# Block attention on four quarters of the array, with each unit's value products joined to the next unit's score products

## The chip, the cores and the metric

The kernel runs on one core of a Trainium2 chip. The metric is the time of one execution on the device in microseconds (us). Three executions of the kernel before took 1776.12, 1776.87 and 1779.88 us, so the median is 1776.87 us.

## The reference, cut to what matters

Attention runs inside chunks of 64 positions, in float32, over 8 batches and 8 heads of 576 positions with 64 features. Its output feeds two feed-forward networks in turn, each applied to all 4608 tokens of 512 features.

```python
scores = scale * np.matmul(q_c, k_c.transpose(0, 1, 2, 4, 3))     # 9 chunks of 64x64 for each batch and head
scores = scores - np.max(scores, axis=-1, keepdims=True)
attn = np.exp(scores); attn = attn / (np.sum(attn, axis=-1, keepdims=True) + 1e-09)
out = np.matmul(attn, v_c)
h = np.maximum(x @ w_in, 0.0);  x = h * h @ w_out                 # 512 -> 2048 -> 512
g = x @ w_gate;  out = (g * sigmoid(g) * (x @ w_val)) @ w_out2    # 512 -> 1536 -> 512
```

## The kernel before, in words

The tokens are cut into nine tiles of 512: eight with the first 512 positions of one batch each, and one with the 64 positions that are left of all eight batches. The attention of one tile is four units; a unit is one pair of heads, so 8 chunks for each of 2 heads, that is 16 score products and 16 value products of 64x64x64 in plain float32. The wide products of the networks are 128x128 by 512 columns, three for each block, because every operand is held as a high and a low part.

The first network (lines 506 to 608) runs a tile as 32 places: `ROW` lists them, alternately a hidden block ("H", 12 wide products, `hidden`) and an output block ("O", 12 wide products, `output1`). The attention of the next tile is hung behind these places. `behind(place)` returns the parts of a unit that belong behind a place: place 2 + 6c + (0, 2, 3 or 6) for the unit c = 0 to 3, for TURN_QK, SCORE, TURN_PROBS and WEIGH. On TensorE only SCORE and WEIGH have work: `score` (line 474) behind places 4, 10, 16, 22, and `weigh` (line 498) behind places 8, 14, 20, 26. The waits of such a visit (`before_score`, `before_weigh`) stand ahead of the last quarter of the wide products of its place. The tile 0's own attention runs ahead of everything, with variants of its own (`turn_probs_ahead`, lines 586 to 604); the last tile's network has no attention behind it. So 8 tiles with 8 visits each are hung behind places.

Within a visit the product of head 0 uses rows 0 to 63 and columns 0 to 63 of the array (partitions 0 to 63 of the operands and of the result), and the product of head 1 uses rows 64 to 127 and columns 64 to 127. Two of the array's four quarters are used, alternately. `score_bank` and `result_bank` are two banks of PSUM.

The other engines work through the same places. Behind an H place ScalarE does `relu_square` (line 718) and VectorE `square_cut` (line 915). Behind SCORE VectorE does `shift` (line 877: maximum, subtraction), ScalarE `exps` (line 702), VectorE `normalize` (line 887). Behind TURN_PROBS VectorE does eight small transposes (`turn_probs`, line 898), behind WEIGH ScalarE evacuates the result (`evac_x`, line 712) and VectorE its low part (`cut_x`, line 909), behind TURN_QK VectorE transposes q and k (`turn_qk`, line 868). The order on each engine is the order written; `behind` gives it by unit. SyncE issues the loads of q and k (line 277, 282) and v (line 295), in the order that `serve` writes, two units ahead for q and k and one for v, each with a wait for the buffer's last reader. GpSimd cuts the weights meanwhile. The second network (from line 611) has no attention in it.

Of the kernel before, what the change touches and what calls it, by code (L numbers as in the profile page):

```python
# [23 lines left out]
F32 = mybir.dt.float32  # L24
F32R = mybir.dt.float32r
ACT = mybir.ActivationFunctionType
ALU = mybir.AluOpType
# [5 lines left out]
def chunk_attention_two_ffn(nc, q, k, v, w_in, w_out1, w_gate, w_val, w_out2, out):  # L33
# [74 lines left out]
    with ctx:  # L108
# [63 lines left out]

        acc = [ctx.enter_context(nc.psum_tensor(f"acc{i}", [P, COLS], F32)) for i in range(4)]
        hb = [ctx.enter_context(nc.psum_tensor(f"hb{i}", [P, COLS], F32)) for i in range(2)]
        ab = [ctx.enter_context(nc.psum_tensor(f"ab{i}", [P, COLS], F32)) for i in range(2)]
        score_bank, result_bank = ab
        turn_bank = acc[0]
# [88 lines left out]
        def _(sp):  # L266
# [19 lines left out]
            def load_v(n, place, c):  # L286
                if not isinstance(n, int) or n >= 2:
                    sp.wait_ge(attn, n - 1)
                for h2 in range(2):
                    head, rows = 2 * c + h2, vn[half(h2), c % 2, :].rearrange("r (g d) -> r g d", d=D)  # L290
                    if place is not None:
                        src = of_tile(v)[place[0], place[1], head].rearrange("(g r) d -> r g d", r=CHUNK)
                    else:
                        src = left(v)[head].rearrange("b r d -> r b d")
                    sp.dma_start(rows, src).then_inc(v_loaded[c % 2], 32)  # L295

# [161 lines left out]
        def _(pe):  # L458
# [80 lines left out]
            def tile1(t, p, more):  # L539
                for place, (kind, f) in enumerate(ROW):  # L540
                    if f >= F1 and not more:
                        continue
                    parts = behind(place) if more else []

                    def before_last():
                        for c, part in parts:
                            if part == SCORE:
                                before_score(UNITS * (t + 1) + c)
                            elif part == WEIGH:
                                before_weigh(UNITS * (t + 1) + c, c)  # L550

                    if kind == "H":
                        hidden(t, p, f, before_last)
                    else:
                        output1(t, f, before_last)
                    for c, part in parts:
                        n = UNITS * (t + 1) + c
                        if part == SCORE:
                            score(n)
                        elif part == WEIGH:  # L560
                            weigh(n, c)
# [10 lines left out]
            keep_warm(34)  # L572
            before_score(0)
            score(0)
# [11 lines left out]
            for n in range(UNITS):  # L586
                if n + 1 < UNITS:
                    before_score(n + 1)
                    score(n + 1)
# [7 lines left out]
                before_weigh(n, n)  # L597
                weigh(n, n)
                if n > 0:
# [95 lines left out]
        def _(act):  # L695
# [15 lines left out]

            def evac_x(n, b, c, stores):
# [3 lines left out]
                nc.scalar.activation(x[:, b, 0, c, :], result_bank[:, :], ACT.Copy).then_inc(x_hi, 1)  # L716

# [9 lines left out]
            def tile1(j, p, more):  # L727
                t = 2 * j + p
                for place, (kind, f) in enumerate(ROW):
                    if kind == "H" and (f < F1 or more):  # L730
                        relu_square(t, f)
                    for c, part in behind(place) if more else []:
                        n = UNITS * (t + 1) + c
                        if part == SCORE:
                            exps(n, PROB)
                        elif part == WEIGH:
                            evac_x(n, 1 - p, c, j + p)
                for c in range(0, DC, 2 if more else 1):
# [12 lines left out]
            for n in range(UNITS):  # L751
                evac_pt_ahead(n)
                if n + 1 < UNITS:
                    exps(n + 1, PROB_AHEAD[(n + 1) % 2])
                evac_x(n, 0, n, 0)
            for f in range(LAG):
# [97 lines left out]
        def _(dve):  # L854
# [22 lines left out]
            def shift(n, prob):  # L877
                dve.wait_ge(scores, n + 1)
                nc.vector.tensor_reduce(top[:, :], groups(score_bank), AX.X, ALU.max).then_inc(sm_max, 1)
# [5 lines left out]
                nc.vector.tensor_tensor(groups(prob), groups(score_bank), spread(top), ALU.subtract).then_inc(sm_shift, 1)  # L885

# [21 lines left out]

            def cut_x(n, b, c):
                dve.wait_ge(x_hi, n + 1)  # L910
                nc.vector.tensor_tensor(x[:, b, 1, c, :], result_bank[:, :], f32(x[:, b, 0, c, :]),
                                        ALU.subtract).then_inc(x_lo, 1)
# [10 lines left out]
            def tile1(t, p, more):  # L923
                for place, (kind, f) in enumerate(ROW):
                    if kind == "H" and (f < F1 or more):
                        square_cut(t, f)
                    for c, part in behind(place) if more else []:
# [3 lines left out]
                        elif part == SCORE:  # L931
                            shift(n, PROB)
                            normalize(n, PROB)
                        elif part == TURN_PROBS:
# [16 lines left out]
            turn_qk(0, 0)  # L951
            shift(0, PROB_AHEAD[0])
            for n in range(UNITS):
# [3 lines left out]
                if n > 0:  # L957
                    cut_x(n - 1, 0, n - 1)
                if n + 1 < UNITS:
                    shift(n + 1, PROB_AHEAD[(n + 1) % 2])  # L960
            cut_x(UNITS - 1, 0, UNITS - 1)
            for f in range(LAG):
# [158 lines left out]
```

## Time and profile before

| | |
|---|---|
| median of three executions | 1776.87 us |
| profiled execution | 1777.41 us |
| its span from the first instruction to the last | 1775.3 us |
| TensorE products busy | 1724.9 us, 97% |
| VectorE / ScalarE / GpSimd busy | 992.5 / 430.9 / 483.9 us |
| score products (L477), 36 visits | 43.8 us |
| value products (L501), 36 visits | 41.3 us |

The busy times are those of the profile's first part and of its groups of instructions. A busy share is an average over the span; what a visit costs is read below from the starts of the wide products around it. The profile lists every float32 product as two MATMULs and two LDWEIGHTS, so the 16 products of a visit are 32 rows.

### The profile page before, as it was taken

How to read it: one execution, taken by the hardware profiler on the slowest of the kernel's cores; microseconds unless marked ns; L12 is line 12 of the kernel's file. 1: busy time of each engine (PE TensorE's matmuls, PEld its weight loads, DVE VectorE, ACT ScalarE, POOL GpSimd, SP SyncE). 2: the span in 40 equal slices, each digit the busy share in tenths (PEclk: the TensorE clock that was granted, in tenths of full speed). 3: DMA queues.
4: the chain of work that ended last, by engine and by line, in shares of the span. 5: the costliest groups of instructions: out<-in, count | busy, mean ns of one | idle time of the engine just before them, and what ended most of it. 6: DMA issues, size and time to landing. Idle time of an engine off the chain costs nothing.

```text
span 1775.3 us, 27141 instructions
## 1 busy us (share of the span) xinstructions
PE 1724.9 (97%) x9576; PEld 1411.4 (80%) x9576; DVE 992.5 (56%) x1514; ACT 430.9 (24%) x696; POOL 483.9 (27%) x718
## 2 busy tenths in 40 slices
PE   6899999999999999999999999999999999999997
PEld 5678888888888888888888878877887788778875
DVE  5874756666475646465433455564556555555551
ACT  1222222222222222222222221132123212232121
POOL 5976766776677000000410010001000100000001
PEclk8999999999999999999999999999999999999999
DMA  8433434343343222120505465525543455435521
GB/s 177 132 93 112 109 111 106 92 133 96 110 113 110 50 52 44 42 43 1 202 27 146 123 219 145 153 78 189 157 147 103 161 149 155 130 90 152 146 73 40
DMA packets 266411, 200.13 MB, mean 113 GB/s; under 512 B 201504, under 2 KB 201504, under 8 KB 264224
## 3 DMA queue, kind: packets, MB, share of 16 engines
q1 hardware_dynamic: 247520, 132.17, 28.6%
q0 software_dynamic: 17600, 57.69, 9.9%
q10 hardware_dynamic: 1152, 8.39, 1.1%
q8 instruction: 90, 1.47, 0.4%
q14 instruction: 49, 0.40, 0.1%
HBM read 155.19 MB, written 42.99 MB: 112 GB/s over the span
## 4 chain that ended last, share of the span: by engine, by line
PE 92%; DVE 4%; issue 2%; SPq 1%; ACT 0%; POOL 0%; DMA 0%; DVEq 0%; ACTq 0%
PE acc L462 38%; PE hb L462 35%; PE ab L462 14%; PE ab L501 2%; PE ab L477 2%; SPq L277 1%; DVE tmp L917 1%; DVE hid L920 0%; DVE tmp L895 0%; POOL out L441 0%; DMA kn<-in_k 0%; PE acc L488 0%; SPq L295 0%; DVE y_out L1008 0%; DVE total L891 0%
## 5 line engine op out<-in xcount | busy, mean ns | idle before, releaser
L462 PE MATMUL hb<-x,w 128*128 128x512 f32 x1728 | 419.6, 391 | 8.7 <-DVE kt L872 6.7
L462 PE MATMUL acc<-hid,w 128*128 128x512 f32 x1728 | 424.4, 395 | 1.4 <-DVE hid L920 1.4
L462 PEld LDWEIGHTS hb<-x,w 128*128 128x128 f32 x1728 | 324.4, 188 | 78.1 <-DVE kt L872 7.6
L462 PEld LDWEIGHTS acc<-hid,w 128*128 128x128 f32 x1728 | 320.0, 188 | 70.6 <-issue 1.8
L462 PE MATMUL acc<-w,hid 128*128 128x512 f32 x1296 | 304.8, 390 | 5.4 <-DVE y_out L1008 3.5
L917 DVE TENSOR_TENSOR tmp<-tmp 128x512 f32<-128x512 f32 x144 | 120.2, 834 | 313.2 <-ACT tmp L722 294.8
L462 PEld LDWEIGHTS acc<-w,hid 128*128 128x128 f32 x1296 | 242.7, 188 | 58.8 <-ACT y_out L788 5.1
L441 POOL DMA_DIRECT2D out<-y_out x72 | 38.0, 530 | 829.7 <-ACT y_out L788 826.6
L462 PE MATMUL hb<-xc,w_slot 128*128 128x512 f32 x1008 | 248.1, 391 | 8.6 <-DVE gated L1037 4.9
L462 PE MATMUL ab<-xc,w_slot 128*128 128x512 f32 x1008 | 246.9, 390 | 0.0
L462 PEld LDWEIGHTS hb<-xc,w_slot 128*128 128x128 f32 x1008 | 188.9, 188 | 51.6 <-DVE gated L1037 6.6
L722 ACT ACTIVATE tmp<-hb 128x512 f32<-128x512 f32 x144 | 86.1, 598 | 569.8 <-PE hb L462 553.9
L462 PEld LDWEIGHTS ab<-xc,w_slot 128*128 128x128 f32 x1008 | 190.0, 188 | 39.7
L920 DVE TENSOR_TENSOR hid<-tmp,hid 128x512 fp32r<-128x512 f32 x144 | 119.4, 829 | 5.8 <-DVE tmp L917 0.3
L906 DVE STREAM_TRANSPOSE pt<-tmp 32x256 f32<-32x256 f32 x256 | 111.7, 436 | 4.2
L803 ACT ACTIVATE hid<-gated 128x512 fp32r<-128x512 f32 x48 | 30.4, 632 | 268.2 <-DVE gated L1073 166.1
L409 POOL DMA_DIRECT2D sums<-cut_out x96 | 88.1, 918 | 19.3 <-POOL cut_out L405 19.3
L725 ACT ACTIVATE hid<-tmp 128x512 fp32r<-128x512 f32 x144 | 91.0, 632 | 4.6
L798 ACT ACTIVATE tmp<-gated 128x512 f32<-128x512 f32 x72 | 45.5, 632 | 132.8 <-DVE gated L1043 60.7
L417 POOL DMA_DIRECT2D b_raw<-mid x4 | 2.9, 726 | 270.0 <-DMA mid<-y_raw 269.0
L1021 DVE TENSOR_TENSOR gated<-gated,tmp 128x512 f32<-128x512 f32 x72 | 49.7, 690 | 22.3 <-ACT tmp L798 21.7
L477 PEld LDWEIGHTS ab<-kt,qt 64*64 64x64 f32 x1152 | 38.7, 142 | 20.8 <-issue 12.0
(98 smaller groups left out, 1443.5 us busy)
## 6 DMA issues: line engine op xcount, KB each, us to landing
w_slot<-sums SPq DMA_DIRECT2D x384, 256.0 KB, 2.8
sums<-cut_out POOLq DMA_DIRECT2D x96, 256.0 KB, 2.9
vn<-in_v SPq DMA_DIRECT2D x72, 128.0 KB
out<-y_out POOLq DMA_DIRECT2D x72, 128.0 KB, 2.7
qn<-in_q SPq DMA_DIRECT2D x128, 64.0 KB
kn<-in_k SPq DMA_DIRECT2D x128, 64.0 KB
mid<-y_raw ACTq DMA_DIRECT2D x8, 1024.0 KB, 4.2
b_raw<-mid POOLq DMA_DIRECT2D x4, 2048.0 KB, 11.7
```

Source lines behind the costliest of these rows:

```text
L409: pool.dma_start(sums[kind, g, :, :, kt, a, PIECE * h:PIECE * h + PIECE].rearrange("i p n -> p i n"), f32(cut_out[:, :, a, :])).then_inc(c ...
L441: pool.dma_start(rows, y_out[half(e), s, :]).then_inc(out_stored, 16)
L462: mm = nc.tensor.matmul(dst, stat[a], mov[b], start=first and i == 0, stop=last and i == 2, skip_group_check=more)
L477: mm = nc.tensor.matmul(score_bank[half(h2), chunk(g)], qt[half(h2), chunk(g)], kt[half(h2), chunk(g)], start=True, stop=True)
L501: mm = nc.tensor.matmul(result_bank[half(h2), chunk(g)], vn[half(h2), c % 2, chunk(g)], pt[half(h2), chunk(g)], start=True, stop=True)
L722: nc.scalar.activation(tmp0[:, :], hb[f % 2][:, :], ACT.Relu).then_inc(h_relu, 1)
L725: nc.scalar.activation(hid1[:, f % RING1, 0, :], tmp0[:, :], ACT.Square).then_inc(h_hi, 1)
L798: nc.scalar.activation((tmp0, tmp2)[n % 2][:, :], src, ACT.Sigmoid).then_inc(c_sig, 1)
L906: turn = nc.vector.transpose(blocks(pt, h2, k, i), blocks(PROB, h2, i, k))
L917: nc.vector.tensor_tensor(tmp1[:, :], tmp0[:, :], tmp0[:, :], ALU.mult).then_inc(h_sq, 1)
L920: nc.vector.tensor_tensor(hid1[:, f % RING1, 1, :], tmp1[:, :], f32(hid1[:, f % RING1, 0, :]), ALU.subtract).then_inc(h_lo, 1)
L1021: tt(gated[n][:, :], src, (tmp0, tmp2)[n % 2][:, :], ALU.mult).then_inc(c_silu, 1)
```

## The change

Three things change together.

1. `score` and `weigh` use all four quarters. The 8 chunks are taken in pairs; chunk b of a pair (b = 0, 1) goes to bank b, and where b is 1 the product of head h2 takes the other half. For scores the rows are those of head h2 and the columns are those of half h2^b; for values it is the other way round.
2. The scores lie in the first halves of the two banks and the value results in the second halves, so `weigh` of unit c stands in one visit with `score` of unit c + 1. Per tile there are five visits (behind places 2, 8, 14, 20, 26) in place of eight.
3. The other parts move: TURN_QK to places 6c (two earlier), SCORE and NORMALIZE to 6c + 2, TURN_PROBS to 6c + 3, WEIGH stays at 6c + 8. VectorE behind a joint place now does shift, cut_x, normalize, and ScalarE evac_x before exps. v is loaded with four DMAs in place of two for each unit.

```diff
-    FIRST, PERIOD = 2, 6
-    TURN_QK, SCORE, TURN_PROBS, WEIGH = 0, 2, 3, 6
+    FIRST, PERIOD = 0, 6
+    TURN_QK, SCORE, WEIGH, NORMALIZE, TURN_PROBS = range(5)
+    AFTER = {TURN_QK: 0, SCORE: 2, WEIGH: 8, NORMALIZE: 2, TURN_PROBS: 3}
     def behind(place):
-        return [(c, part) for c in range(UNITS) for part in (TURN_QK, SCORE, TURN_PROBS, WEIGH)
-                if FIRST + PERIOD * c + part == place]
+        return [(c, part) for part in (TURN_QK, SCORE, WEIGH, NORMALIZE, TURN_PROBS) for c in range(UNITS)
+                if FIRST + PERIOD * c + AFTER[part] == place]
...
+        scored = ab_all[:, :, 0:HALF]
+        weighed = lambda ahead: acc_all[:, 1:3, 0:HALF] if ahead else ab_all[:, :, HALF:COLS]
+        QUADRANTS = [(b, h2) for b in range(2) for h2 in range(2)]
...
-                for h2 in range(2):
-                    head, rows = 2 * c + h2, vn[half(h2), c % 2, :].rearrange("r (g d) -> r g d", d=D)
+                for b, h2 in QUADRANTS:
+                    head = 2 * c + h2
+                    rows = vn[half(h2 ^ b), c % 2, :].rearrange("r (g b d) -> r g b d", b=2, d=D)[:, :, b, :]
...
-            def before_score(n):
+            def before_score(n, c=0, ahead=False):
                 pe.wait_ge(qk_turned, 2 * (n + 1))
                 if counted(n):
                     pe.wait_ge(sm_shift, n)
+                if not ahead:
+                    pe.wait_ge(x_lo, n - 1 if c > 0 else n)
             def score(n):
-                for g in range(GROUPS):
-                    for h2 in range(2):
-                        mm = nc.tensor.matmul(score_bank[half(h2), chunk(g)], qt[half(h2), chunk(g)],
+                for g2 in range(GROUPS // 2):
+                    for b, h2 in QUADRANTS:
+                        g = 2 * g2 + b
+                        mm = nc.tensor.matmul(scored[half(h2 ^ b), b, chunk(g2)], qt[half(h2), chunk(g)],
                                               kt[half(h2), chunk(g)], start=True, stop=True)
...
-            def weigh(n, c):
-                for g in range(GROUPS):
-                    for h2 in range(2):
-                        mm = nc.tensor.matmul(result_bank[half(h2), chunk(g)], vn[half(h2), c % 2, chunk(g)],
-                                              pt[half(h2), chunk(g)], start=True, stop=True)
+            def weigh(n, c, ahead=False):
+                for g2 in range(GROUPS // 2):
+                    for b, h2 in QUADRANTS:
+                        mm = nc.tensor.matmul(weighed(ahead)[half(h2), b, chunk(g2)], vn[half(h2 ^ b), c % 2, chunk(2 * g2 + b)],
+                                              pt[half(h2 ^ b), chunk(GROUPS // 2 * b + g2)], start=True, stop=True)
...
+                if not ahead and c < UNITS - 1:
+                    act.wait_ge(sm_shift, n + 2)
...
+                if not ahead:
+                    dve.wait_ge(attn, n)
```

The last two pairs of lines stand in `evac_x` and in `shift`. The remaining lines of the diff give `shift`, `evac_x` and `cut_x` views of two half banks in place of one whole bank, with the same number of elements.

## Rows read from the trace of the kernel before

**Rows 1.** The page: busy times, chain by engine, one group of weight loads

```profile
PE 1724.9 (97%) x9576; PEld 1411.4 (80%) x9576; DVE 992.5 (56%) x1514; ACT 430.9 (24%) x696; POOL 483.9 (27%) x718
...
PE 92%; DVE 4%; issue 2%; SPq 1%; ACT 0%; POOL 0%; DMA 0%; DVEq 0%; ACTq 0%
...
L462 PEld LDWEIGHTS hb<-x,w 128*128 128x128 f32 x1728 | 324.4, 188 | 78.1 <-DVE kt L872 7.6
```

**Rows 2.** Groups of TensorE by shape: busy us, mean ns, idle before and releaser

```profile
L477 PE MATMUL ab<-kt,qt 64*64 64x64 f32 x1152 | 43.8, 229 | 7.8 <-DVE kt L872 7.8
L501 PE MATMUL ab<-pt,vn 64*64 64x64 f32 x1152 | 41.3, 221 | 0.0
```

**Rows 3.** Timeline of TensorE in tile 3: start us, duration, group

```profile
311.06 1.15 PE L477 MATMUL ab<-kt,qt 64*64 64x64 f32 x32
312.13 3.02 PE L462 MATMUL acc<-hid,w 128*128 128x512 f32 x12
...
317.71 2.88 PE L462 MATMUL acc<-hid,w 128*128 128x512 f32 x12
320.43 2.88 PE L462 MATMUL hb<-x,w 128*128 128x512 f32 x12
323.24 1.15 PE L501 MATMUL ab<-pt,vn 64*64 64x64 f32 x32
...
342.18 1.15 PE L501 MATMUL ab<-pt,vn 64*64 64x64 f32 x32
```

**Rows 4.** Bank tile's instructions in two score visits: min/median/max ns of one

```profile
L477 PE MATMUL ab<-kt,qt x64: 218/218/267, 311.1 to 330.9; 64*64 64x64 f32 x64
```

**Rows 5.** The start of that visit in stretches: TensorE products and loads in flight (x)

```profile
311.06:311.11 0.05, 0.05 (x2) 0.05 (x2) 1.00 0.40 51
311.11:311.16 0.05, 0.05 (x2) 0.05 (x4) 1.00 0.36 54
311.16:311.22 0.06, 0.06 (x4) 0.06 (x6) 1.00 0.69 111
311.22:311.28 0.06, 0.06 (x6) 0.06 (x6) 1.00 1.01 169
```

**Rows 6.** Timeline of VectorE and ScalarE behind one SCORE and one WEIGH

```profile
314.27 0.69 DVE L885 TENSOR_TENSOR tmp<-ab,top 128x512 f32<-128x512 f32 x1
317.63 3.59 DVE L906 STREAM_TRANSPOSE pt<-tmp 32x256 f32<-32x256 f32 x8
325.32 0.68 DVE L911 TENSOR_TENSOR x<-ab,x 128x512 fp32r<-128x512 f32 x1
```

**Rows 7.** The same stretch, ScalarE

```profile
314.99 0.63 ACT L704 ACTIVATE tmp<-tmp 128x512 f32<-128x512 f32 x1 [2.57 <-DVE tmp L885]
...
324.52 0.58 ACT L716 ACTIVATE x<-ab 128x512 fp32r<-128x512 f32 x1
```

**Rows 8.** Timeline at a tile's start: place 0's relu, its cut, a turn, place 2

```profile
359.91 0.60 ACT L722 ACTIVATE tmp<-hb 128x512 f32<-128x512 f32 x1 [2.80 <-PE hb L462]
...
361.51 1.11 DVE L920 TENSOR_TENSOR hid<-tmp,hid 128x512 fp32r<-128x512 f32 x1
...
367.96 0.67 DVE L872 STREAM_TRANSPOSE kt<-kn 128x512 f32<-128x512 f32 x1
...
362.43 2.88 PE L462 MATMUL hb<-x,w 128*128 128x512 f32 x12
```

**Rows 9.** Timeline of the first tile: place 2, the stalled place 4, q's turn

```profile
57.11 2.88 PE L462 MATMUL hb<-x,w 128*128 128x512 f32 x12
...
69.23 1.65 PE L462 MATMUL hb<-x,w 128*128 128x512 f32 x3 [4.47 <-DVE kt L872]
...
67.88 0.70 DVE L872 STREAM_TRANSPOSE qt<-qn 128x512 f32<-128x512 f32 x1
```

**Rows 10.** Timeline ahead of tile 0: a score visit's wait, and v's DMA issues on SyncE

```profile
32.20 1.97 PE L477 MATMUL ab<-kt,qt 64*64 64x64 f32 x32 [6.75 <-DVE kt L872]
...
16.75 1.29 SPq L295 DMA_DIRECT2D vn<-in_v  x2
```

More of the change, by code:

```diff
@@ L170, in chunk_attention_two_ffn @@
         assert 8 * KB <= BASE1 and at + END2 <= nc.sbuf_usable_end
-        acc = [ctx.enter_context(nc.psum_tensor(f"acc{i}", [P, COLS], F32)) for i in range(4)]
+        acc_all = ctx.enter_context(nc.psum_tensor("acc", [P, 4, COLS], F32))
         hb = [ctx.enter_context(nc.psum_tensor(f"hb{i}", [P, COLS], F32)) for i in range(2)]
-        ab = [ctx.enter_context(nc.psum_tensor(f"ab{i}", [P, COLS], F32)) for i in range(2)]
-        score_bank, result_bank = ab
+        ab_all = ctx.enter_context(nc.psum_tensor("ab", [P, 2, COLS], F32))
+        acc = [acc_all[:, i, :] for i in range(4)]
+        ab = [ab_all[:, i, :] for i in range(2)]
+        HALF = COLS // 2
+        two_banks = lambda a: a.rearrange("p b (g k) -> p b g k", k=CHUNK)
+        scored = ab_all[:, :, 0:HALF]
+        weighed = lambda ahead: acc_all[:, 1:3, 0:HALF] if ahead else ab_all[:, :, HALF:COLS]
+        slots = lambda a: a.rearrange("p (b g k) -> p b g k", b=2, k=CHUNK)
+        tokens = lambda a: a.rearrange("p (g b k) -> p b g k", b=2, k=CHUNK)
+        QUADRANTS = [(b, h2) for b in range(2) for h2 in range(2)]
         turn_bank = acc[0]
@@ L288, in load_v @@
                     sp.wait_ge(attn, n - 1)
-                for h2 in range(2):
-                    head, rows = 2 * c + h2, vn[half(h2), c % 2, :].rearrange("r (g d) -> r g d", d=D)
+                for b, h2 in QUADRANTS:
+                    head = 2 * c + h2
+                    rows = vn[half(h2 ^ b), c % 2, :].rearrange("r (g b d) -> r g b d", b=2, d=D)[:, :, b, :]
                     if place is not None:
-                        src = of_tile(v)[place[0], place[1], head].rearrange("(g r) d -> r g d", r=CHUNK)
+                        src = of_tile(v)[place[0], place[1], head].rearrange("(g b r) d -> b r g d", b=2, r=CHUNK)[b]
                     else:
-                        src = left(v)[head].rearrange("b r d -> r b d")
-                    sp.dma_start(rows, src).then_inc(v_loaded[c % 2], 32)
+                        src = left(v)[head].rearrange("(g b) r d -> b r g d", b=2)[b]
+                    sp.dma_start(rows, src).then_inc(v_loaded[c % 2], 16)
             def serve(n, here, after):
@@ L572, in _ @@
             keep_warm(34)
-            before_score(0)
+            before_score(0, ahead=True)
             score(0)
@@ L587, in _ @@
                 if n + 1 < UNITS:
-                    before_score(n + 1)
+                    before_score(n + 1, ahead=True)
                     score(n + 1)
@@ L710, in evac_pt_ahead, with evac_x @@
                 nc.scalar.activation(pt[:, :], turn_bank[:, :], ACT.Copy).then_inc(pt_ready, 1)
-            def evac_x(n, b, c, stores):
+            def evac_x(n, b, c, stores, ahead=False):
                 act.wait_ge(attn, n + 1)
@@ L715, in evac_x @@
                     act.wait_ge(mid_stored[b], 16 * stores + 16)
[L716 removed]
+                if not ahead and c < UNITS - 1:
+                    act.wait_ge(sm_shift, n + 2)
+                nc.scalar.activation(tokens(x[:, b, 0, c, :]), two_banks(weighed(ahead)), ACT.Copy).then_inc(x_hi, 1)
             def relu_square(t, f):
@@ L733, in tile1 @@
                         n = UNITS * (t + 1) + c
-                        if part == SCORE:
+                        if part == WEIGH:
+                            evac_x(n, 1 - p, c, j + p)
+                        elif part == NORMALIZE:
                             exps(n, PROB)
-                        elif part == WEIGH:
-                            evac_x(n, 1 - p, c, j + p)
                 for c in range(0, DC, 2 if more else 1):
@@ L875, in _, with shift @@
             spread = lambda a: a[:, :].unsqueeze(2).to_broadcast([P, GROUPS, CHUNK])
-            def shift(n, prob):
+            by_bank = lambda a: a[:, :].rearrange("p (b g) -> p b g", b=2)
+            def shift(n, prob, ahead=False):
                 dve.wait_ge(scores, n + 1)
-                nc.vector.tensor_reduce(top[:, :], groups(score_bank), AX.X, ALU.max).then_inc(sm_max, 1)
+                if not ahead:
+                    dve.wait_ge(attn, n)
+                nc.vector.tensor_reduce(by_bank(top), two_banks(scored), AX.X, ALU.max).then_inc(sm_max, 1)
                 dve.wait_ge(sm_max, n + 1)
@@ L884, in shift @@
                     dve.wait_ge(probs_turned, n - 1)
-                nc.vector.tensor_tensor(groups(prob), groups(score_bank), spread(top), ALU.subtract).then_inc(sm_shift, 1)
+                nc.vector.tensor_tensor(slots(prob[:, :]), two_banks(scored),
+                                        by_bank(top).unsqueeze(3).to_broadcast([P, 2, GROUPS // 2, CHUNK]),
+                                        ALU.subtract).then_inc(sm_shift, 1)
             def normalize(n, prob):
@@ L907, in turn_probs, with cut_x @@
                 turn.then_inc(pt_ready, 1)
-            def cut_x(n, b, c):
+            def cut_x(n, b, c, ahead=False):
                 dve.wait_ge(x_hi, n + 1)
-                nc.vector.tensor_tensor(x[:, b, 1, c, :], result_bank[:, :], f32(x[:, b, 0, c, :]),
+                nc.vector.tensor_tensor(tokens(x[:, b, 1, c, :]), two_banks(weighed(ahead)), tokens(f32(x[:, b, 0, c, :])),
                                         ALU.subtract).then_inc(x_lo, 1)
@@ L932, in tile1 @@
                             shift(n, PROB)
+                        elif part == NORMALIZE:
                             normalize(n, PROB)
```

14 lines of the change are left out of this document (7 added, 7 removed).

## The prediction, made before the changed kernel was run

> **What bounds the kernel now.** I read the page's busy times and chain first. TensorE is busy for 1724.9 of 1775.3 us and holds 92% of the chain that ended last [rows 1], so a microsecond taken from TensorE's own stream is a microsecond of the kernel, as long as nobody it waits for falls behind. Then I read the groups of TensorE by shape: the two attention groups have 1152 rows each, 36 visits of 32 rows, and stand at 43.8 and 41.3 us busy, and almost no idle time stands before them outside the start [rows 2]. Busy time does not say what a visit costs, because the wide products around it also slow down. For that I read the timeline of TensorE in a tile in the middle.
>
> A place without a visit takes 320.43 - 317.71 = 2.72 us from start to start. Six places with two visits among them, from one value visit to the next, take 342.18 - 323.24 = 18.94 us [rows 3]. Six plain places are 16.32 us, so two visits cost 2.62 us, 1.31 us each. All 64 visits hung behind places cost about 84 us together, and this is what the change works on.
>
> How much of a visit is products? One row lasts 218 ns as the profile models it, and the group of 32 lasts 1.15 us [rows 3, 4]. The last of them therefore starts 1.15 - 0.218 = 0.93 us after the first: 16 products at about 0.93 / 16 = 0.058 us each. So 1.31 us is 0.93 us of products, at 58 ns for each, and 0.38 us that is paid once for each visit, for the change from 128x128 by 512 to 64x64 and back. A part of that 0.38 is visible: the group of wide products behind the visit lasts 3.02 us where others last 2.88 [rows 3].
>
> **The change, part by part.**
>
> *Fewer visits.* Three value visits of a tile join a score visit. Both have the same shape, the waits of both are ahead of the wide products' last quarter, and nothing stands between them. A join saves the 0.38 us once. 3 joins x 8 tiles x 0.377 us (1.31 - 0.933) = 9.05 us. Bounds: nothing (if going from scores to values costs as much as going out and in), and 24 x 0.38 = 9.1 us. I take 9.05, because within a visit the steps from one product to the next are even, and the two parts differ in addresses alone.
>
> *Four quarters.* The 64 parts of 16 products keep their number of instructions. What can change is the step of 58 ns. Two things could set it: how long a quarter is occupied by its own product, so that two quarters in turn give half of that, or something of which TensorE has only one. The start of a visit in stretches of 50 to 60 ns tells them apart in part [rows 5]. In the first 50 ns two products' rows and two loads are in flight, which is one float32 product. The second product uses neither the rows nor the columns of the first, and every operand has been ready for long. Still its loads first appear in the second stretch (4 loads in flight, still 2 products), and its products in the third (4). From there each step brings two more. So the loads of a quarter that is free do not start with those of the first; they follow them, one product's loads after the other's, and the product follows its load. If that line of loads is one line for all quarters, its pitch of about 53 ns and a few ns between are the 58 ns, and two more quarters gain nothing. The bounds are 0 and half of the time of the products, 64 x 0.93 / 2 = 29.8 us; I take 0, because rows 5 show a free quarter that is not used at once. It is the largest uncertainty of the sum, and its other end is the first rival.
>
> The Trainium skill, in "TensorEngine Tiling (Array Packing)", section "Tiling Modes", says that 64x64 gives four independent tiles, and that different tiles can load weights and multiply in parallel. By that rule the sum would take the other end, 29.8 us more; the stretches above show two independent tiles whose loads are one behind the other, which agrees with it only in part.
>
> *The moved parts.* VectorE behind a joint place: the subtraction ends at 314.96, and ScalarE's exponentials follow [rows 6, 7]. Now ScalarE evacuates the value result first (0.58) and VectorE cuts it (0.68) while ScalarE does the exponentials (0.63). `normalize` thus starts some 0.6 us later, and the eight transposes of the probabilities end at 317.63 + 3.59 + 0.6 = 321.8, counted on that tile's clock. TensorE wants them six places after the visit at 311.06, ahead of the last quarter, at about 327.9. There are 6 us to spare, so cost 0. The result is cut one period ahead of its next wait, cost 0.
>
> The tighter one is q and k. They are turned behind H place 6c, and wanted ahead of the last quarter of the H place two later. At a tile's start, relu of place 0 starts at 359.91, the cut ends at 361.51 + 1.11 = 362.62 (a slow one; GpSimd is at work), two transposes of about 0.65 us bring 363.9, and TensorE wants them at 362.43 + 9 x 0.227 = 364.5 [rows 8]. So 0.6 us is left where VectorE is slow, and about 1.2 where it is not. Cost 0; with the cover gone every microsecond of lateness is paid 32 times, so this is a rival below. The last visit of a tile, values alone, stays where it was.
>
> *The first tile.* There VectorE is far behind, and TensorE stalls for 4.47 us at place 4 for the turn of k, which starts at 67.88, behind the cut of place 2 [rows 9]. The turn moves ahead of that cut, so by two slow VectorE operations of some 4.5 us, but it is wanted two places (5.4 us) earlier: from 57.11 + 2.04 = 59.2 it waits until about 64.7, 5.5 us. The same happens at place 8. Since VectorE is the bound there, with the same operations in another order, I expect the tile to end within a few us of before: 0, bounds -3 and +5.
>
> *The loads of v.* Two DMA issues take 1.29 us on SyncE [rows 10]. Four of half the size take between 1.3 and 2.6 us. In the loop SyncE waits most of the time, so cost 0. At the start two units' v stand in the queue ahead of the k for which TensorE waits 6.75 us [rows 10], so 0 to 2.6 us are added; I take 0.6, near the lower end, because an earlier stall in that queue takes in part of it.
>
> *Sum.* Against the profiled execution: 1777.41 - 9.05 + 0.6 = 1768.96 us. The profiled execution lies 0.54 us over the median of the runs shown, so the median should be 1768.4 us, 0.5% less.
>
> **The rivals.**
>
> *B, four quarters run at twice the rate.* For it: the profile's two quarters overlap, with 218 ns for a row and a step of 58. Against it: rows 5. It gives 29.8 us more in the tiles, and some 2 us more from the 8 parts ahead of tile 0: 1768.4 - 31.8 = 1736.6 us. The visit with 32 products would add about 1.3 us in place of 2.24. Something between (loads of two quarters of a column side by side) would give 1745 to 1760.
>
> *C, neighbours in the new order hinder each other: slower.* Before, each product differs from the one ahead in rows and columns. Now the order of quarters is rows 0,1,0,1 with columns 0,1,1,0 for scores, and rows 0,1,1,0 with columns 0,1,0,1 for values. In each part 7 of 15 steps share a half with the product ahead: 64 x 7 = 448 steps. If each of them costs what the first step of a visit costs over the others (products at 311.16 against 311.06, 0.107 - 0.058 = 0.049 us [rows 5]), that is 22 us: 1790 us. It decides against the kernel before from 9 us / 448 = 20 ns a step. Against it: the wide products all use all rows, and their loads of 188 ns are hidden in a pitch of 0.227 us [rows 1, 3], so a load beside a product on the same rows is nothing new.
>
> The Trainium skill, in "TensorE: Matmul & The Clock Gate", section "Part 3: Packing small matmuls — row/col tiling", says that a weight load overlaps products in flight only where the row group differs. By that rule the 224 shared steps of the value parts alone would be dear; the wide products' hidden loads in this trace speak against it as it stands, though they say nothing of half an array.
>
> *D, VectorE comes late.* If the turn of k is 0.3 us late on average in all 32 periods, the 9 us are gone: about 1777 us, no change. It needs VectorE 0.9 us slower at that point than the slow case above. The profile speaks against it.
>
> **How the numbers follow.** The forecast has 0.56, its own range from 1764 to 1775 (the bounds of the first tile and of v). B has 0.22, what lies between it and the forecast 0.05. C has 0.12, D 0.05. The predicted time is the forecast's, 1768.4. The range has to take in B to hold 8 in 10: from 1736 to 1775. Less than 0.2%, 3.6 us, can't be told from no change. Faster: 0.56 + 0.22 + 0.05 less a little for the upper end of the forecast, 0.82. Within 0.2%: 0.06, D and that end. Slower: C, 0.12.
>
> **What would show it.** Five visits a tile in the timeline, the joint ones of 64 rows. If I am right, they last from their first row to the next wide product 2.0 us (32 x 0.058 and the way out), and a period of six places lasts 16.32 + 2.24 = 18.56 us; under B it is about 17.6, under C over 19. The group of the products then still has a step of 58 ns; a step near 30 shows the first wrong. The turn of k should stand as releaser before wide products only in the first tile. Idle time of TensorE before the wide products in later tiles would show D. A stall before the first visits that is longer by more than 3 us would show the first tile's or v's cost wrong.

## The result: 1749.8 us, three times the forecast gain

The changed kernel takes 1749.8 us (median of four, 1748.67 to 1750.49) against 1776.49 us for the kernel before, a ratio of 0.985 with a 95% interval from 0.983 to 0.986. That is 26.7 us less. I had forecast 8.5 us less. The direction was right, the size was not: rival B, to which I had given 0.22, describes what TensorE does, and waits that my sum had at 0 ate part of it.

The page of the changed kernel (busy times, chain by engine) and its groups of TensorE by shape (busy us, mean ns, idle before):

```profile
PE 1687.0 (96%) x9576; PEld 1379.9 (79%) x9576; DVE 989.5 (57%) x1514; ACT 430.7 (25%) x696; POOL 481.5 (28%) x718
...
PE 91%; DVE 4%; issue 2%; SPq 1%; DMA 1%; ACT 0%; POOL 0%; DVEq 0%; ACTq 0%
...
L491 PE MATMUL ab<-kt,qt 64*64 64x64 f32 x1152 | 26.8, 235 | 9.4 <-DVE kt L888 9.4
L515 PE MATMUL ab<-pt,vn 64*64 64x64 f32 x1024 | 21.4, 222 | 0.0
```

TensorE is still the bound. The score products have the same 1152 rows as before and are busy for 26.8 us in place of 43.8 [rows 2], with the mean of one row about as it was (235 and 229 ns). So more rows lie side by side. The same seen in time, in the third tile (timeline: start us, duration, group):

```profile
302.39 0.69 PE L491 MATMUL ab<-kt,qt 64*64 64x64 f32 x32
302.91 0.65 PE L515 MATMUL ab<-pt,vn 64*64 64x64 f32 x32
303.49 3.02 PE L473 MATMUL acc<-hid,w 128*128 128x512 f32 x12
...
320.03 0.69 PE L491 MATMUL ab<-kt,qt 64*64 64x64 f32 x32
```

A joint visit follows the next at 320.03 - 302.39 = 17.64 us. The same six places took 18.94 [rows 3], and I forecast 18.56 for two quarters and 17.6 for four. The 32 products of the visit take 303.49 - 302.39 = 1.10 us to the next wide product, about as long as 16 took before (312.13 - 311.06 = 1.07). And the start of such a visit in stretches, as in rows 5 (the rows of this visit's products and of their weight loads in flight, behind the two busy times):

```profile
302.39:302.44 0.05, 0.05 (x4) 0.05 (x4) 1.00 1.23 197
302.45:302.50 0.05, 0.05 (x4) 0.05 (x8) 1.00 0.98 141
302.50:302.55 0.05, 0.05 (x8) 0.05 (x12) 1.00 0.46 69
```

Where two rows and two loads were in flight in the first 50 ns [rows 5], there are four of each now, and the stretches go up by four where they went up by two. Nothing stands in one line.

**Where the gain went.** A plain period of six places is 16.32 us, so a joint visit costs 17.64 - 16.32 = 1.32 us. A visit alone costs 0.855 us (from the first experiment below). A tile has 3 x 1.32 + 2 x 0.855 = 5.67 us of visits where it had 8 x 1.31 = 10.48. Eight tiles should give 38.5 us. Up to the last value visit of all (829.64 us before, 804.96 now) the profiled executions differ by 24.7. The other 2.2 of their 26.9 us lie behind it, where the change has no part. What is missing from the 38.5 is in two places, both with a wait of TensorE (us in total, times, longest):

```profile
PE hb L473 <- DVE kt L888: 15.5, 5, 5.9
```

It was 6.7 in the kernel before. It is made of two waits in the first tile, and of three at the start of tiles 2, 4 and 6 (the first tile is tile 0). The timelines of TensorE and VectorE at the start of tile 2:

```profile
239.80 0.69 PE L515 MATMUL ab<-pt,vn 64*64 64x64 f32 x32
...
259.60 2.20 PE L473 MATMUL hb<-x,w 128*128 128x512 f32 x9
265.19 1.18 PE L473 MATMUL hb<-x,w 128*128 128x512 f32 x3 [3.39 <-DVE kt L888]
266.30 1.14 PE L491 MATMUL ab<-kt,qt 64*64 64x64 f32 x32
...
253.62 1.44 DVE L966 COPY y_raw<-acc 128x512 f32<-128x512 f32 x2
262.02 0.77 DVE L938 TENSOR_TENSOR tmp<-tmp 128x512 f32<-128x512 f32 x1 [6.97 <-issue]
...
264.47 0.66 DVE L888 STREAM_TRANSPOSE kt<-kn 128x512 f32<-128x512 f32 x1
...
355.67 0.69 DVE L938 TENSOR_TENSOR tmp<-tmp 128x512 f32<-128x512 f32 x1 [2.75 <-ACT tmp L738]
```

Two tiles are one round of the loop. At its end VectorE jumps back, and then does nothing for 7 us, waiting for nothing that the profile shows ("issue"). At the start of tile 3, without a jump, it is idle for 2.75 us in the same place, for ScalarE (the last line), so about 4 of the 7 us come with the jump. Its first square comes at 262.02, the turn of k at 264.5 to 265.1, and TensorE wants that turn two places after the start of the tile, from 261.6 on. From the last value visit of a tile to the next score visit it is 22.6 us in the other tiles (147.09 to 169.71), and 26.50, 24.50 and 24.44 at the three jumps: 3.9 + 1.9 + 1.8 = 7.6 us.

The first jump costs another 1.3 us behind the score visit. After the wait of 3.39 us TensorE's granted clock (the figure behind the number of rows) is low, in the visit itself 0.50, which is the level of 1.2 GHz:

```profile
266.30:267.37 1.07, 1.07 (x34) 0.50 0.62 102
267.37:271.06 3.69, 3.69 (x16) 0.75 1.05 254
```

The 12 wide products behind the visit take 3.69 us in place of 2.85, and the next visit comes after 18.45 us, in tile 1 after 17.17. Behind the waits of the other two jumps the visits last 0.69 us as elsewhere. From last value visit to last value visit a tile takes 92.71 us, and 97.87, 94.61 and 94.53 with a jump: 8.9 us in all.

The kernel before had such an idle time too and turned k two places later, where it was hidden. Its timeline of VectorE at the same jump:

```profile
258.73 1.44 DVE L944 COPY y_raw<-acc 128x512 f32<-128x512 f32 x2
265.79 0.69 DVE L917 TENSOR_TENSOR tmp<-tmp 128x512 f32<-128x512 f32 x1 [5.62 <-issue]
```

What is VectorE idle for? The profile's view of DMA has a queue that it calls "instruction". It moves 0.01 MB at 260.1 us, and VectorE's first square comes 1.9 us later, at 262.02. So it is at the other two jumps (449.4 and 451.30, 636.7 and 638.58) and at the first jump of the kernel before (263.9 and 265.79). At the start of tile 3, from 350 to 360 us, this view has no instruction transfer. That VectorE waits for its own instructions there is thus likely; no run here changes this alone, so it is not shown.

The first tile is the other place. Up to its last value visit the kernels are level (146.97 and 147.09 us), though the tile's visits are 4.8 us shorter, so 4.9 us are lost there. 38.5 - 8.9 - 4.9 = 24.7 us.

### The profile page after: what moved, and what is told of

Its sections match the earlier page's. It is cut to its first block, busy times and chain, and to the rows that moved or that the text cites. A ratio compares the mean times of both kernels' runs of the same rounds, so it can differ in the third digit from the quotient of the medians.

```text
span 1748.5 us, 27365 instructions
## 1 busy us (share of the span) xinstructions
PE 1687.0 (96%) x9576; PEld 1379.9 (79%) x9576; DVE 989.5 (57%) x1514; ACT 430.7 (25%) x696; POOL 481.5 (28%) x718
## 3 DMA queue, kind: packets, MB, share of 16 engines
q1 hardware_dynamic: 248672, 132.18, 29.8%
q10 hardware_dynamic: 1152, 8.39, 1.2%
## 4 chain that ended last, share of the span: by engine, by line
PE 91%; DVE 4%; issue 2%; SPq 1%; DMA 1%; ACT 0%; POOL 0%; DVEq 0%; ACTq 0%
PE acc L473 38%; PE hb L473 36%; PE ab L473 15%; PE ab L491 1%; SPq L287 1%; DVE tmp L938 1%; PE ab L515 1%; DMA kn<-in_k 1%; DVE tmp L916 0%; DVE hid L941 0%; DVE kt L888 0%; POOL out L452 0%; DVE total L912 0%; PE acc L502 0%; DVE qt L888 0%
## 5 line engine op out<-in xcount | busy, mean ns | idle before, releaser
L473 PE MATMUL hb<-x,w 128*128 128x512 f32 x1728 | 420.2, 391 | 16.3 <-DVE kt L888 15.5
L473 PEld LDWEIGHTS acc<-hid,w 128*128 128x128 f32 x1728 | 323.6, 189 | 71.3 <-issue 2.2
L404 POOL TENSOR_SCALAR cut_out<-cut_raw 128x256 fp32r<-128x256 f32 x48 | 21.0, 438 | 116.9 <-DMA cut_raw<-in_moe_w_val 59.4
```

The source lines that it names most:

```text
L404: nc.gpsimd.tensor_scalar(cut_out[:, 0:4, 0, :], raw4, 1.0, 1.0, ALU.mult, ALU.mult).then_inc(cut_hi, 1)
L473: mm = nc.tensor.matmul(dst, stat[a], mov[b], start=first and i == 0, stop=last and i == 2, skip_group_check=more)
```

## The experiments

**1. Four quarters without the joint visits.** The changed kernel with its parts at the old places; the waits are adapted, nothing else.

```diff
-    AFTER = {TURN_QK: 0, SCORE: 2, WEIGH: 8, NORMALIZE: 2, TURN_PROBS: 3}
+    AFTER = {TURN_QK: 2, SCORE: 4, WEIGH: 8, NORMALIZE: 4, TURN_PROBS: 5}
...
-        return [(c, part) for part in (TURN_QK, SCORE, WEIGH, NORMALIZE, TURN_PROBS) for c in range(UNITS)
+        return [(c, part) for c in range(UNITS) for part in (TURN_QK, SCORE, NORMALIZE, TURN_PROBS, WEIGH)
...
-                    pe.wait_ge(x_lo, n - 1 if c > 0 else n)
+                    pe.wait_ge(x_lo, n)
...
-                if not ahead and c < UNITS - 1:
-                    act.wait_ge(sm_shift, n + 2)
```

> The changed kernel with its four quarters but with eight visits a tile at the old places (no visit joined, q and k turned where they were). Theory Q (four quarters halve the pitch of the products, 58 to 29 ns, which is most of the gain): each visit from the last wide product ahead of it to the first behind it is 0.94 us in place of 1.40, 64 x 0.454 = 29 us less, some 2 less ahead of tile 0, some 2 more for v's loads: about 1747 us, as fast as or faster than the full change, with no wait at the tiles' starts. Rival J (the pitch halves only because score and value products share a visit and the queue stays full): 0.93 us for 16 products remain, about 1777 us.

Measured: 1744.18 us, ratio 0.981 (0.978 to 0.983). That is 5.6 us less than the full change (6.5 us in the profiled executions). Its timeline of TensorE:

```profile
206.65 0.69 PE L491 MATMUL ab<-kt,qt 64*64 64x64 f32 x32
207.28 3.02 PE L473 MATMUL acc<-hid,w 128*128 128x512 f32 x12
...
218.38 0.69 PE L515 MATMUL ab<-pt,vn 64*64 64x64 f32 x32
...
224.68 0.69 PE L491 MATMUL ab<-kt,qt 64*64 64x64 f32 x32
```

The six places with two visits take 224.68 - 206.65 = 18.03 us, 0.855 us for each visit over the plain places. The first to last row is 0.69 - 0.218 = 0.47 us for 16 products, 29 ns each. So the quarters alone halve the pitch, and joining has no part in that. Rival J is gone.

**2. Joint visits in two quarters.** The changed kernel with `h2` in place of `h2 ^ b` everywhere, and v in two DMAs as before.

```diff
-                        mm = nc.tensor.matmul(scored[half(h2 ^ b), b, chunk(g2)], qt[half(h2), chunk(g)],
+                        mm = nc.tensor.matmul(scored[half(h2), b, chunk(g2)], qt[half(h2), chunk(g)],
...
-                        mm = nc.tensor.matmul(weighed(ahead)[half(h2), b, chunk(g2)], vn[half(h2 ^ b), c % 2, chunk(2 * g2 + b)],
-                                              pt[half(h2 ^ b), chunk(GROUPS // 2 * b + g2)], start=True, stop=True)
+                        mm = nc.tensor.matmul(weighed(ahead)[half(h2), b, chunk(g2)], vn[half(h2), c % 2, chunk(2 * g2 + b)],
+                                              pt[half(h2), chunk(GROUPS // 2 * b + g2)], start=True, stop=True)
```

> The changed kernel with its five visits a tile, but in two quarters as before and with v in two DMAs. Theory Q: 24 joins save 0.377 us each, 9 us; the waits at the start of every second tile (TensorE for the turn of k, 3.9 + 1.9 + 1.8 us longer than a period without them) stay, because q and k are turned behind place 0: about 1775 us. My prediction's sum, which has no such waits: 1767.5 us. Rival J (joining is what speeds the products): about 1750 us.

Measured: 1775.82 us, ratio 0.9992 (0.9979 to 1.0005). The joint visits save what I had computed, and the kernel is no faster:

```profile
187.54 1.15 PE L490 MATMUL ab<-kt,qt 64*64 64x64 f32 x32
188.52 1.10 PE L514 MATMUL ab<-pt,vn 64*64 64x64 f32 x32
189.55 3.02 PE L472 MATMUL acc<-hid,w 128*128 128x512 f32 x12
...
206.10 1.09 PE L490 MATMUL ab<-kt,qt 64*64 64x64 f32 x30
...
PE hb L472 <- DVE kt L887: 15.5, 5, 5.2
```

A period is 206.10 - 187.54 = 18.56 us, the number of the prediction to the digit, and the wait for the turn of k is the 15.5 us of the full change. The moved parts cost about as much as the joins bring. This is the kernel whose time my sum computed, 1767.5 us, and it missed by 8: the three tiles with a jump take 8.2 us more than the others. The products go to the two banks of PSUM as in the change, and still have a step of (1.15 - 0.218) / 16 = 0.058 us. So it is the quarters that bring the 29 ns, not the banks.

**3. One quarter in a row.** The kernel before with the loops of `score` exchanged.

```diff
-                for g in range(GROUPS):
-                    for h2 in range(2):
+                for h2 in range(2):
+                    for g in range(GROUPS):
```

> The kernel before with one edit: a score visit does the eight products of head 0 one after the other, all in one quarter of the array, then those of head 1 in the other; value visits are as before. Theory O (a quarter is occupied by its own product for about 117 ns, and the pitch is that divided by the quarters used in turn): score visits take 16 x 0.117 = 1.87 us from first row to last, value visits stay at 0.93. Theory L, of my prediction (one line of weight loads, one after the other, whatever the quarter): score visits stay at 0.93 too. By O the whole is some 33 us slower, about 1810 us.

Measured in one run: 1802.12 us, against 1775.18 for the kernel before. Two visits of it, and the start of one in stretches:

```profile
329.00 1.15 PE L501 MATMUL ab<-pt,vn 64*64 64x64 f32 x32
330.08 3.02 PE L462 MATMUL acc<-hid,w 128*128 128x512 f32 x12
...
335.75 1.90 PE L477 MATMUL ab<-kt,qt 64*64 64x64 f32 x32
337.57 2.81 PE L462 MATMUL acc<-hid,w 128*128 128x512 f32 x11
...
335.75:335.80 0.05, 0.05 (x1) 0.05 (x1) 1.00 0.68 118
335.81:335.85 0.04, 0.04 (x1) 0.04 (x2) 1.00 0.69 122
```

The value visit, still in two quarters, is 1.08 us to the next wide product, the score visit 1.82. Theory O holds and my theory of one line of loads (theory L in the expectation) falls. The stretches show why I had misread rows 5. Here one product after the other is in one quarter, and a single row is in flight for the first 100 ns: the two rows of one float32 product do not start together. The two rows in the first stretch of rows 5 were thus the first halves of two products, side by side in two quarters. The visit is somewhat shorter than the 1.87 us expected from first to last row (1.90 - 0.218 = 1.68), as the first products of head 1 start in their free quarter beside the last ones of head 0. That is also why the whole is 26.9 us slower and not the 33 expected.

**4. Two quarters that share rows, or columns.** The changed kernel with the order of the quarters changed; `weigh` likewise.

```diff
-                for g2 in range(GROUPS // 2):
-                    for b, h2 in QUADRANTS:
+                for h2 in range(2):
+                    for g2, b in [(g2, b) for g2 in range(GROUPS // 2) for b in range(2)]:
```

> The changed kernel with one edit, the order of the quarters within a part: scores alternate between the two quarters that share the same 64 rows (head 0's eight products, then head 1's), values between the two that share the same 64 columns. Theory O (each quarter is on its own): two quarters in turn, so 58 ns for a product and 0.93 us for each part, as before the change, whichever half is shared; joint parts 1.88 us in place of 0.94, about 30 us slower than the change, 1778 us. Theory R (a weight load can't run beside a product on the same rows): scores clearly over 0.93, values 0.93.

Measured in one run: 1774.73 us, against the 1778 expected. A visit with scores alone, a joint visit and a visit with values alone:

```profile
172.95 0.97 PE L491 MATMUL ab<-kt,qt 64*64 64x64 f32 x32
...
208.65 0.80 PE L491 MATMUL ab<-kt,qt 64*64 64x64 f32 x26
209.24 0.27 PE L515 MATMUL ab<-pt,vn 64*64 64x64 f32 x1
209.28 0.28 PE L491 MATMUL ab<-kt,qt 64*64 64x64 f32 x3
...
209.46 0.93 PE L515 MATMUL ab<-pt,vn 64*64 64x64 f32 x29
210.31 1.89 PE L473 MATMUL acc<-hid,w 128*128 128x512 f32 x7
...
245.11 0.98 PE L515 MATMUL ab<-pt,vn 64*64 64x64 f32 x32
```

The visit takes 210.31 - 208.65 = 1.66 us in place of 1.10: the pitch is back at that of two quarters, apart from the changes from one pair to the other, where all four are in use for a moment. A joint visit has three such changes, and 3 x 0.117 = 0.35 us is what it is shorter than the one in two quarters (189.55 - 187.54 = 2.01 us in the second experiment). The visits with scores alone and with values alone, which use pairs with the same rows and with the same columns, last equally long (0.97 and 0.98 us). Sharing rows or columns costs nothing that shows; only sharing a quarter does. Rival C, and theory R with it, is gone.

**5. The first unit one place later.** The changed kernel; scores, softmax and turn of the probabilities of the unit c = 0 stand one place later, the turn of q and k stays.

```diff
-                if FIRST + PERIOD * c + AFTER[part] == place]
+                if FIRST + PERIOD * c + AFTER[part] + (c == 0 and part in (SCORE, NORMALIZE, TURN_PROBS)) == place]
```

> The changed kernel with one edit: the scores of each tile's first unit, and what follows them on the other engines, one place later (scores behind place 3, turn of the probabilities behind 4; q and k still turned behind 0, values still behind 8). Theory L (VectorE comes 6 to 7 us late out of its loop's jump, and TensorE waits for its turn of k): one place is 2.7 us, so the three waits shrink from 3.9, 1.9 and 1.8 to about 1.2, 0 and 0, and the wait at the first tile's place 2 by up to 2.7: 6 to 9 us less than the change, about 1742 us. Rival R (the loads of q or k are late): no less than 1750, since the wait moves along with the turn that follows the loads; also no less if the later chain makes the value products wait.

Measured: 1743.99 us, ratio 0.981 (0.979 to 0.984), 5.8 us less than the change, a little short of the 6 to 9 expected. At the jump ahead of tile 2 the wait is 1.22 us in place of 3.39:

```profile
240.41 0.69 PE L515 MATMUL ab<-pt,vn 64*64 64x64 f32 x32
...
266.37 0.96 PE L473 MATMUL acc<-hid,w 128*128 128x512 f32 x3 [1.22 <-DVE kt L888]
...
PE hb L473 <- DVE kt L888: 9.4, 1, 9.4
```

The three tiles with a jump take 1.5, 1.6 and 0.1 us more than the others, 3.2 in place of 8.9. The first tile did not gain. Its first wait, now at place 3, is 2.55 us in place of 3.60, and the one at place 8 is 9.4 us in place of 5.95. There VectorE is behind with everything, and what TensorE doesn't wait for at one place it waits for at the next.

**6. The early turn alone, in the kernel before.**

```diff
-                if FIRST + PERIOD * c + part == place]
+                if FIRST + PERIOD * c + part - 2 * (c == 0 and part != WEIGH) == place]
```

> The kernel before with one edit: in each tile the first unit's turn of q and k, scores, softmax and turn of the probabilities stand two places earlier (0, 2, 3), its values where they were (8). No quarter and no visit changes. Theory L (VectorE comes late out of its loop's jump, and place 2 is too early for it): TensorE waits for the turn of k at the start of tiles 2, 4 and 6, some 4 + 2 + 2 us, so about 1784 us. Rival: no wait, 1777 us.

Measured: 1782.69 us, ratio 1.004 (1.003 to 1.005). With no quarter and no visit changed, the early turn makes the kernel 7.5 us slower. The wait of TensorE at the first jump:

```profile
265.44 0.96 PE L462 MATMUL hb<-x,w 128*128 128x512 f32 x3 [0.81 <-DVE kt L872]
```

The three tiles with a jump take 2.0, 1.9 and 1.9 us more than the others, 5.8 us in all where the kernel before has 0.2. So theory L's waits are there, a little smaller than its 4 + 2 + 2. The profiled execution is only 2.9 us slower than that of before, as its first tile ends 3.2 us earlier (143.80 against 146.97); the nine executions lie between 1778.85 and 1786.18 us. What the rest of the 7.5 is made of is not shown.

**7. v in four DMAs, in the kernel before.** The edit is that of `load_v` in the change, with the halves as they were.

> The kernel before with one edit: v of each unit loaded with four DMAs of 64 KB in place of two of 128 KB. If the longer queue on SyncE delays unit 3's k ahead of tile 0: the wait for the turn of k at 32 us grows by 1 to 2 us and the time with it, about 1778.2 us. If not: 1776.5.

Measured: 1775.95 us, ratio 0.9992 (0.9979 to 1.0005), no difference that the runs can tell. Four issues take 2.58 us on SyncE in place of 1.29 [rows 10], and the wait of unit 3 is 7.76 in place of 6.75 in the profiled execution:

```profile
17.38 2.58 SPq L296 DMA_DIRECT2D vn<-in_v  x4
...
33.97 1.98 PE L478 MATMUL ab<-kt,qt 64*64 64x64 f32 x32 [7.76 <-DVE kt L873]
```

The visit starts at 33.97 in place of 32.20 [rows 10], 1.8 us later, and in the change at 33.87. The delay doesn't last: the first tile's last value visit is at 145.49, against 146.97 before. So a cost of 1 us may be there, and the runs don't tell it from none.

**8. A short store at the jump.** ScalarE starts the 1 MB store of an odd tile just when VectorE jumps. Here this store is cut to 64 KB, and the rest of its place in memory is written at the end of the even tiles with other data, so the odd tiles get wrong numbers in the second network.

```diff
-                    act.dma_start(mid[j, p], y_raw[p][:, :, :].rearrange("p c n -> p (c n)")).then_inc(mid_stored[p], 16)
+                    if p == 0:
+                        act.dma_start(mid[j, 0], y_raw[0][:, :, :].rearrange("p c n -> p (c n)")).then_inc(mid_stored[0], 16)
+                        act.dma_start(mid[j, 1][:, P:], y_raw[0][:, :, :].rearrange("p c n -> p (c n)")[:, P:]).then_inc(mid_stored[0], 16)
+                    else:
+                        act.dma_start(mid[j, 1][:, 0:P], y_raw[1][:, 0, 0:P]).then_inc(mid_stored[1], 16)
```

> The changed kernel with the store of the odd tiles' result cut to 64 KB, and the rest of that place in memory written at the end of the even tiles instead, with other data: the second network gets wrong numbers for the odd tiles, and does the same work. VectorE jumps back in its loop at the end of each odd tile, just as the 1 MB store starts. Theory S (the instructions that VectorE fetches after its jump are held up by the store's packets): its idle time after the three jumps, 18.2 us in all in the changed kernel, falls to some 10 or less, and TensorE's waits for the turn of k at the starts of tiles 2, 4 and 6 shrink by as much, 5 to 7 us. Rival: the fetch takes its time by itself, 18 us and the same waits stay.

Measured in one run: 1746.72 us. VectorE's idle time after the jumps in the changed kernel, and then in this one:

```profile
DVE tmp L938 <- issue: 18.2, 3, 7.0
```

```profile
DVE tmp L942 <- issue: 14.5, 3, 5.0
```

It falls by 3.7 us, not by the 8 that theory S wanted; from the last value visit to the next score visit it is 23.6 to 23.8 us at the jumps, so 3.1 us are left of the 7.6. The three idle times are 4.8 to 5.0 us each, in place of 5.6 to 7.0. In this one execution the store thus holds the jump up by 0.7 to 2.2 us each time. Some 5 us of each come without it, 2.75 of them as at a tile's start without a jump. Here too the instruction queue moves 0.01 MB 1.9 us ahead of VectorE's first square (259.1 and 260.96 us).

**9. Everything two places later, joined.** The changed kernel with the parts where the kernel before had them, so that the jump and the first tile have their cover back.

```diff
-    FIRST, PERIOD = 0, 6
+    FIRST, PERIOD = 2, 6
...
-                if FIRST + PERIOD * c + AFTER[part] == place]
+                if FIRST + PERIOD * c + AFTER[part] - 2 * (c == UNITS - 1 and part == WEIGH) == place]
```

> The changed kernel with everything two places later, where the kernel before had it: q and k turned behind places 2, 8, 14, 20, scores behind 4, 10, 16, 22 with the values of the unit ahead joined from place 10 on, the last unit's values alone behind 26. Theory L plus Q: no wait at the tiles' starts, four quarters and 24 joins: the run with quarters alone (1744.2) less 24 x 0.36 = 8.6 us: about 1735.6 us. Against it: the last unit's probabilities have four places in place of six, with some 0.5 us to spare, so up to 8 waits of about 1 us.

Measured: 1736.42 us (five runs, 1734.62 to 1738.68), ratio 0.978 (0.976 to 0.979): 13.4 us less than the change and the fastest kernel of this study. Its last value visit of the first tile, a joint visit with the scores alone at the jump, and its wait:

```profile
142.18 0.69 PE L515 MATMUL ab<-pt,vn 64*64 64x64 f32 x32
...
262.85 0.97 PE L473 MATMUL hb<-x,w 128*128 128x512 f32 x3 [0.27 <-DVE kt L888]
263.74 0.69 PE L491 MATMUL ab<-kt,qt 64*64 64x64 f32 x32
...
PE hb L473 <- DVE kt L888: 4.3, 3, 2.8
```

The first tile ends 4.9 us earlier than in the change (142.18 against 147.09), and the wait at the jump is 0.27 us. The tiles with a jump take 0.8, 0.4 and 0.0 us more than the others in place of 8.9 in all. That is 4.9 + 7.7 = 12.6 of the 13.4 us. Against the first experiment it is 7.8 us less, where 24 joins of 0.36 were to give 8.6.

## Why the prediction was wrong, point by point

- *What bounds the kernel, what a visit costs.* Right: TensorE's stream is the bound, a visit costs 1.31 us, and 0.93 of it is products.
- *Fewer visits*, 9.05 us. Right in size: the joint period in two quarters is 18.56 us, as computed (experiment 2).
- *Four quarters*, taken as 0 with 29.8 us as the other end. This step failed. I took the two rows in flight at the start of a visit [rows 5] for the two halves of one product, and concluded that the free quarter waits in a line of loads. They were the first halves of two products in two quarters. Experiment 3 shows one row where I had read two: a product holds its own quarter for 2 x 58 = 117 ns, and the pitch is that by the number of quarters in use, 117, 58 or 29 ns. The quarters bring 64 x (1.31 - 0.855) = 29.1 us in the tiles, close to the other end that I had named, 29.8. The rows could have told that this reading is not the only one: the stretch with four loads and two products is explained by two independent quarters as well, and no other row of before tells the two readings apart. An even chance for B would have been honest.
- *Rival C, neighbours that share a half*, 448 steps of 0.049 us. The price came from the same misread rows: the 0.107 us are the step to the second half of the first product. Pairs that share their rows are as fast as pairs that share their columns (experiment 4).
- *The two rules beside rivals B and C.* The Trainium skill, in "TensorEngine Tiling (Array Packing)", section "Tiling Modes", has four independent tiles at 64x64, which load weights and multiply in parallel. This trace agrees, with 29 ns a product. I had set the rule aside on the strength of a misread row. The Trainium skill, in "TensorE: Matmul & The Clock Gate", section "Part 3: Packing small matmuls — row/col tiling", says that a weight load overlaps products in flight only where the row group differs. The measurement decides against it here: quarters with the same rows take 0.97 us for a visit, quarters with the same columns 0.98 (experiment 4).
- *The moved parts*, cost 0. This step failed too, with 8.9 us in the change and 8.2 in the kernel that my sum computed (experiment 2). I checked the turn of k at a tile's start [rows 8] at the start of an odd tile, where VectorE has not jumped. The idle time was in the trace of before: 17.0 us in three waits of VectorE with "issue" as releaser, the longest 5.8. I had read that view for TensorE's waits and not asked what hides VectorE's own. It was hidden by two places, and the change took them away. Rival D named the place, a late turn of k, but as an average over all periods with a chance of 0.05.
- *The first tile*, 0 with bounds of -3 and +5. The mechanism was right (VectorE is the bound there, waits of 3.60 and 5.95 us where 5.5 and as much were expected). The size came out near the upper bound: 4.9 us over what the later places give (experiment 9). In two quarters, the case that I computed, it was 1.0 us: the tile ends at 146.85, with visits that are 1.1 us shorter than before (experiment 2). Why four quarters lose more there stays open; all of these are single executions.
- *The loads of v*, 0.6 us: within what the runs leave open (experiment 7).

The two misses have opposite signs. The first alone would have put the time near rival B's 1736.6 us; experiment 9, which takes away most of the second, stands at 1736.42. That it agrees to 0.2 us is partly luck: 3.6 us of its gain in the profiled execution lie behind the last value visit, where the change has no part, and the 2 us that B expected ahead of tile 0 did not come (the last value visit there is at 48.84 us, 45.72 before).

## What to carry to other kernels

Before counting on hidden work that moves, list the idle times of every engine on its path that no releaser explains, above all behind a loop's jump, and ask how many places of cover each has; the same edit can be worth its gain or nothing by where it is put. To read how parts of the array overlap, find a stretch in which only one of them is used, or make one: the number of rows in flight means nothing until it is known how many rows belong to one product and when its second starts.

## What the runs showed of the hardware

- A float32 product of 64x64x64 is two rows of 58 ns each in one quarter. Quarters are independent: two in turn give 58 ns a product, four give 29, and two that share rows are as fast as two that share columns.
- Products of different quarters do not start in the order written. In experiment 4 the first row of a value product starts at 209.24, ahead of three rows of score products at 209.28 that are written before it.
- Behind VectorE's jump back in its loop it is idle for 5.6 to 8.0 us in the traces with the 1 MB store, and for 4.8 to 5.0 in the one without, where 2.75 is usual at a tile's start. At the three jumps of the changed kernel, the first one before and the first one of experiment 8 the idle time ended 1.9 us after a transfer of the queue named "instruction".
- After an idle time of 3.39 us TensorE's granted clock was 0.50 in the next visit, and a visit of 0.69 us took 1.14.
